# Chunk buffers, causal masks and the order of work at the mixing in a float32 retention and mixer kernel

## The edit

- The chunks of q, k and v have three buffers instead of two (`NQ = 3`); a chunk is loaded when the outputs of the chunk three before it are done. `prob` has one buffer instead of two.
- The constants hold one triangle of 128 x 128 and 8 decays for each row instead of 8 masks of 128 x 128, and the carry as 4 columns instead of 256. VectorE multiplies triangle and decays to the masks `causal` in SBUF. The small constants are loaded by ScalarE's queue, the identity and the output decays by SyncE's.
- Ahead of the loop two weight pieces are issued instead of three, and each later chunk is followed by one piece.
- `keys_values(0)` comes behind `outputs(0)`.
- In ScalarE's loop the split of z tile 0 moves from turn 11, ahead of the sines, to the end of turn 10, and that of tile 1 from turn 12 to the end of turn 11; VectorE's part of tile 0 moves from turn 12 to turn 11.
- On TensorE the last `theta` comes before the last two `turn_x`, and these lie between parts of `mix(0)`.

```diff
+C_TRI = 0
+C_SCORE = C_TRI + P
+C_KEY = C_SCORE + H
+C_CARRY = C_KEY + H
+C_QUARTER = C_CARRY + H // 2
+C_IDENT = C_QUARTER + 1
+C_OUT = C_IDENT + P
+N_CONST = C_OUT + DM
...
+        causal = sb("causal", [P, 2, 4 * P])
...
-            qkv_in = sb("qkv_in", [P, 2, 4 * DM], within=early)
-            prob = sb("prob", [P, 2, 2, 4 * P], within=early)
+            qkv_in = sb("qkv_in", [P, NQ, 4 * DM], within=early)
+            prob = sb("prob", [P, 2, 4 * P], within=early)
...
+        sb("beyond", [P, NQ * 4 * DM + 2 * 4 * P + 2 * DM + 3 * H * D // 2 + 8 * DM - 8 * S - 2 * N_TOK_B * PIECE])
...
             def load_chunk(g):
-                if g >= 2:
-                    sp.wait_ge(y_ready, g - 1)
-                sp.dma_start(qkv_in[:, g % 2, :], qkv[g]).then_inc(chunk_in[g % 2], 16)
+                if g >= NQ:
+                    sp.wait_ge(y_ready, g - NQ + 1)
+                if g == NQ:
+                    sp.wait_ge(kv_ready, 1)
+                sp.dma_start(qkv_in[:, g % NQ, :], qkv[g]).then_inc(chunk_in[g % NQ], 16)
...
             sp.dma_start(qkv_in[:, 0, 0:2 * DM], qkv[0, :, 0:2 * DM]).then_inc(first_qk_in, 16)
-            sp.dma_start(cst[:, C_MASK:C_OUT], consts[:, C_MASK:C_OUT]).then_inc(mask_in, 16)
             sp.dma_start(qkv_in[:, 0, 2 * DM:4 * DM], qkv[0, :, 2 * DM:4 * DM]).then_inc(chunk_in[0], 16)
-            sp.dma_start(cst[:, C_OUT:N_CONST], consts[:, C_OUT:N_CONST]).then_inc(const_in, 16)
+            sp.dma_start(cst[:, C_OUT:N_CONST], consts[:, C_OUT:N_CONST]).then_inc(decay_in, 16)
             load_chunk(1)
-            for i in range(NSTAGE):
+            for i in range(P_TOK_A):
                 load_piece(i)
-            piece = NSTAGE
+            piece = P_TOK_A
             for g in range(2, NG):
                 load_chunk(g)
...
+            act.dma_start(cst[:, 0:C_OUT], consts[:, 0:C_OUT]).then_inc(const_in, 16)
             act.wait_ge(const_in, 16)
             for g in range(NG + 2):
...
-                if g == NG - 1:
-
-                    act.wait_ge(y_ready, NG)
-                    act.wait_ge(zr_ready, NC)
-                    act.wait_ge(zi_ready, NC)
-                    z_high(0)
                 if g >= 2:
                     waves(g - 2)
...
                 if 1 <= g <= NG:
                     whole_turns(g - 1)
-                if g == NG:
+                if g == NG - 2:
+                    act.wait_ge(zr_ready, NC)
+                    act.wait_ge(zi_ready, NC)
+                    act.wait_ge(y_ready, NG - 1)
+                    z_high(0)
+                if g == NG - 1:
+                    act.wait_ge(y_ready, NG)
                     z_high(1)
...
             dve.memset(idle[:, :], 0.0).then_inc(idle_ready, 1)
-            dve.wait_ge(mask_in, 16)
+            dve.wait_ge(const_in, 16)
+            dve.tensor_tensor(causal[:, :, :].rearrange("p r (h t) -> p (r h) t", t=P), triangle, score_decay,
+                              ALU.mult).then_inc(causal_ready, 1)
+            dve.wait_ge(causal_ready, 1)
             weigh(0)
-            dve.wait_ge(const_in, 16)
+            dve.wait_ge(decay_in, 16)
...
-                if g == NG:
+                if g == NG - 1:
                     z_low(0)
...
             for g in range(NG):
-                if g % NC < NC - 1:
+                if g and g % NC < NC - 1:
                     keys_values(g)
                 outputs(g)
+                if g == 0:
+                    keys_values(0)
...
+            theta(NG - 1)
+            mix(0, range(0, 2))
             turn_x(NG - 2)
-            theta(NG - 1)
-            mix(0, range(0, J_A))
+            mix(0, range(2, 6))
             turn_x(NG - 1)
+            mix(0, range(6, J_A))
             mix(1, range(0, J_A))
```

More of the change, by code:

```diff
@@ L24 @@
 NSTAGE = 3
+NQ = 3
 TILES = 3
@@ L115, in bank @@
             return ps[:, n, :]
[L117 to L122, removed]
+        triangle = cst[:, C_TRI:C_SCORE].unsqueeze(1).to_broadcast([P, H, P])
+        score_decay = cst[:, C_SCORE:C_KEY].unsqueeze(2).to_broadcast([P, H, P])
+        key_decay = cst[:, C_KEY:C_CARRY].unsqueeze(2).to_broadcast([P, H, D])
+        carry = cst[:, C_CARRY:C_QUARTER].unsqueeze(2).to_broadcast([P, H // 2, D])
+        quarter = cst[:, C_QUARTER:C_IDENT]
+        ident = cst[:, C_IDENT:C_OUT]
+        out_decay = cst[:, C_OUT:N_CONST].rearrange("p (r n) -> p r n", r=2)
         def heads(ap):
@@ L166, in retention_mixer_mlp @@
         const_in = sem("const_in")
-        mask_in = sem("mask_in")
+        decay_in = sem("decay_in")
+        causal_ready = sem("causal_ready")
         first_qk_in = sem("first_qk_in")
-        chunk_in = [sem(f"chunk_in{i}") for i in range(2)]
+        chunk_in = [sem(f"chunk_in{i}") for i in range(NQ)]
         piece_in = [sem(f"piece_in{i}") for i in range(NSTAGE)]
@@ L279, in decay_keys @@
                 n = b * (NC - 1) + c
-                pool.wait_ge(chunk_in[g % 2], 16 * (g // 2 + 1))
+                pool.wait_ge(chunk_in[g % NQ], 16 * (g // NQ + 1))
                 if n >= 2:
                     pool.wait_ge(kv_ready, n - 1)
-                pool.tensor_tensor(heads(k_dec[:, n % 2, :]), heads(qkv_in[:, g % 2, 2 * DM:3 * DM]),
+                pool.tensor_tensor(heads(k_dec[:, n % 2, :]), heads(qkv_in[:, g % NQ, 2 * DM:3 * DM]),
                                    key_decay, ALU.mult).then_inc(key_ready, 1)
@@ L291, in carry_state @@
                 pool.wait_ge(state_ready, b * (NC - 1) + c)
-                pool.tensor_tensor(carried[:, :], state[:, g % 2, :], carry, ALU.mult).then_inc(carried_ready, 1)
+                pool.tensor_tensor(carried[:, :].rearrange("p (h d) -> p h d", d=D),
+                                   state[:, g % 2, :].rearrange("p (h d) -> p h d", d=D), carry,
+                                   ALU.mult).then_inc(carried_ready, 1)
             def z_low(n):
@@ L459, in weigh @@
                 dve.wait_ge(score_ready, g + 1)
-                dve.tensor_tensor(prob[:, g % 2, :, :], ps[:, BK_SCORE:BK_SCORE + 2, :], causal,
+                dve.tensor_tensor(prob[:, :, :], ps[:, BK_SCORE:BK_SCORE + 2, :], causal[:, :, :],
                                   ALU.mult).then_inc(prob_ready, 1)
@@ L615, in scores @@
                 if g:
-                    pe.wait_ge(chunk_in[g % 2], 16 * (g // 2 + 1))
+                    pe.wait_ge(chunk_in[g % NQ], 16 * (g // NQ + 1))
                     pe.wait_ge(prob_ready, g)
@@ L623, in scores @@
                         mm = pe.matmul(ps[:, BK_SCORE + r, i * P:(i + 1) * P],
-                                       qkv_in[rows, g % 2, DM + i * P:DM + (i + 1) * P],
-                                       qkv_in[rows, g % 2, i * P:(i + 1) * P], start=True, stop=True)
+                                       qkv_in[rows, g % NQ, DM + i * P:DM + (i + 1) * P],
+                                       qkv_in[rows, g % NQ, i * P:(i + 1) * P], start=True, stop=True)
                 mm.then_inc(score_ready, 1)
@@ L638, in keys_values @@
                                        k_dec[:, n % 2, h * D:(h + 1) * D],
-                                       qkv_in[:, g % 2, 3 * DM + h * D:3 * DM + (h + 1) * D],
+                                       qkv_in[:, g % NQ, 3 * DM + h * D:3 * DM + (h + 1) * D],
                                        start=True, stop=True, skip_group_check=True)
@@ L654, in outputs @@
                                       state[rows, g % 2, i * D:(i + 1) * D],
-                                      qkv_in[rows, g % 2, i * P:(i + 1) * P], start=i // 2 == 0, stop=False,
+                                      qkv_in[rows, g % NQ, i * P:(i + 1) * P], start=i // 2 == 0, stop=False,
                                       skip_group_check=True)
                 pe.wait_ge(prob_ready, g + 1)
-                pe.wait_ge(chunk_in[g % 2], 16 * (g // 2 + 1))
+                pe.wait_ge(chunk_in[g % NQ], 16 * (g // NQ + 1))
                 for r in range(2):
@@ L663, in outputs @@
                         mm = pe.matmul(ps[cols, BK_Y + r, i // 2 * P:(i // 2 + 1) * P],
-                                       qkv_in[:, g % 2, 3 * DM + h * D:3 * DM + (h + 1) * D],
-                                       prob[:, g % 2, r, i * P:(i + 1) * P], start=not c and i // 2 == 0,
+                                       qkv_in[:, g % NQ, 3 * DM + h * D:3 * DM + (h + 1) * D],
+                                       prob[:, r, i * P:(i + 1) * P], start=not c and i // 2 == 0,
                                        stop=True, skip_group_check=True)
@@ L834, in _constants @@
     c = np.zeros((P, N_CONST), np.float64)
-    mask = np.triu(np.ones((P, P)))[:, None, :] * (gamma[None, :] ** -(at[:, None] + 1.0))[:, :, None]
-    c[:, C_MASK:C_OUT] = mask.reshape(P, H * P)
+    c[:, C_TRI:C_SCORE] = np.triu(np.ones((P, P)))
+    c[:, C_SCORE:C_KEY] = gamma[None, :] ** -(at[:, None] + 1.0)
+    c[:, C_KEY:C_CARRY] = gamma[None, :] ** (P - 1.0 - at[:, None])
+    c[:, C_QUARTER] = np.pi / 2
```

(2 more changed lines are left out.)

## The program it belongs to

```python
def _attn_ref(q, k, v):                       # retention with a decay for each head
    gamma = 1.0 - 2.0 ** (-5.0 - np.arange(H, dtype=np.float32))
    scale = 1.0 / np.sqrt(D)
    for t in range(S):
        state = gamma[None, :, None, None] * state + np.einsum('bhd,bhe->bhde', k[:, :, t], v[:, :, t])
        y[:, :, t] = scale * np.einsum('bhd,bhde->bhe', q[:, :, t], state)

def _moe_ref(x, w_theta, w_tok_r, w_tok_i, w_ch):
    theta = x @ w_theta
    zr, zi = x * np.cos(theta), x * np.sin(theta)
    y = np.einsum('ts,bsd->btd', w_tok_r, zr) + np.einsum('ts,bsd->btd', w_tok_i, zi)
    u = x + y
    return u + np.maximum(u @ w_ch, 0.0)

def _moe2_ref(x, w_tok1, w_tok2, w_ch1, w_ch2):
    xt = x.transpose(0, 2, 1)
    u = x + (np.maximum(xt @ w_tok1, 0.0) @ w_tok2).transpose(0, 2, 1)
    return u + np.maximum(u @ w_ch1, 0.0) @ w_ch2
```

## The kernel as it stood

| | before |
|---|---|
| median of 3 runs | 473.44 us (472.64 to 476.13) |
| the profiled execution: its time, its span | 474.59 us, 472.7 us |
| TensorE busy (matmuls) | 453.4 us, 96% of the span |
| TensorE weight loads | 397.0 us, 84% |
| VectorE busy | 158.5 us, 34% |
| ScalarE busy | 104.3 us, 22% |
| GpSimd busy | 124.6 us, 26% |
| DMA read, written | 28.25 MB, 3.15 MB |
| mean granted clock of TensorE | 0.989 |

### Profiler output for the unedited kernel

The page is one execution under the profiler, slowest core; times in us unless marked ns, Lnnn a source line. Parts: engine busy times, 40 slices in busy tenths (PEclk is TensorE's granted clock), DMA queues, the critical chain, the costliest instruction groups (busy, mean ns, idle before and its releaser), DMA issues.

```text
span 472.7 us, 6204 instructions
## 1 busy us (share of the span) xinstructions
PE 453.4 (96%) x2748; PEld 397.0 (84%) x2748; DVE 158.5 (34%) x226; ACT 104.3 (22%) x157; POOL 124.6 (26%) x80
## 2 busy tenths in 40 slices
PE   4998999798999999999999999999999999999996
PEld 2786777697999999999988988888888888888885
DVE  1579988724411121033433521111311111311112
ACT  0346544642221202001222321111111111111110
POOL 1330232113515414179990892000000000000000
PEclk8899999989999999999999999999999999999999
DMA  8746645004200000014441000000200000200002
GB/s 292 297 166 265 265 162 200 1 0 134 89 1 1 0 1 0 1 45 150 163 134 44 1 0 1 0 1 0 89 1 0 1 0 0 90 0 1 0 0 90
DMA packets 8458, 31.79 MB, mean 67 GB/s; under 512 B 880, under 2 KB 1904, under 8 KB 7024
## 3 DMA queue, kind: packets, MB, share of 16 engines
q1 hardware_dynamic: 8432, 31.40, 18.4%
HBM read 28.25 MB, written 3.15 MB: 66 GB/s over the span
## 4 chain that ended last, share of the span: by engine, by line
PE 83%; DMA 5%; DVE 3%; issue 3%; ACT 3%; POOL 1%; SPq 0%; POOLq 0%; DVEq 0%; ACTq 0%
PE ps L606 80%; DMA qkv_in<-qkv 4%; DMA cst<-consts 2%; PE ps L756 1%; POOL k_dec L283 1%; PE ps L623 1%; DVE w_a L453 1%; ACT w_a L342 1%; PE ps L677 1%; DVE res L600 1%; ACT turn L366 0%; DVE res L479 0%; POOL carried L292 0%; ACT fold L362 0%; ACT z_split L371 0%
## 5 line engine op out<-in xcount | busy, mean ns | idle before, releaser
L606 PE MATMUL ps<-u,w_a 128*128 128x512 f32 x432 | 103.3, 389 | 0.0
L606 PEld LDWEIGHTS ps<-u,w_a 128*128 128x128 f32 x432 | 81.1, 188 | 16.8
L594 DVE SCALAR_TENSOR_TENSOR w_sq<-ps,w_sq 128x512 fp32r<-128x512 f32 x36 | 24.9, 692 | 156.7 <-ACT w_sq L434 156.7
L606 PE MATMUL ps<-w_a,z_split 128*128 128x384 f32 x384 | 68.0, 334 | 2.3 <-DVE z_split L510 2.3
L606 PEld LDWEIGHTS ps<-w_a,z_split 128*128 128x128 f32 x384 | 66.7, 188 | 2.6 <-issue 2.5
L434 ACT ACTIVATE w_sq<-ps 128x512 fp32r<-128x512 f32 x36 | 21.5, 598 | 168.1 <-PE ps L606 168.1
L606 PE MATMUL ps<-w_sq,z_split 128*128 128x512 f32 x216 | 51.9, 389 | 0.0
L606 PE MATMUL ps<-w_sq,w_b 128*128 128x512 f32 x216 | 51.4, 389 | 0.0
L606 PEld LDWEIGHTS ps<-w_sq,z_split 128*128 128x128 f32 x216 | 40.5, 188 | 8.4
L606 PEld LDWEIGHTS ps<-w_sq,w_b 128*128 128x128 f32 x216 | 40.5, 188 | 8.4
L606 PE MATMUL ps<-u,w_sq 128*128 128x384 f32 x192 | 35.0, 337 | 0.0
(11 more groups left out here) (66 smaller groups left out, 468.8 us busy)
## 6 DMA issues: line engine op xcount, KB each, us to landing
stage<-weights SPq DMA_DIRECT2D x28, 512.0 KB, 3.2
qkv_in<-qkv SPq DMA_DIRECT2D x11, 1024.0 KB, 5.6
cols_out<-res SPq DMA_DIRECT2D x12, 256.0 KB, 2.3
qkv_in<-qkv SPq DMA_DIRECT2D x2, 512.0 KB, 5.6
cst<-consts SPq DMA_DIRECT2D x1, 512.0 KB, 5.3
cst<-consts SPq DMA_DIRECT2D x1, 452.5 KB, 8.3
```

The lines of the kernel that those rows point to most:

```text
L594: dve.scalar_tensor_tensor(out=h2[:, f % 2, 1, :], in0=bank(BK_H2 + f % 4), scalar=0.0, in1=f32(h2[:, f % 2, 0, :]), op0=ALU.max, op1=ALU. ...
L606: mm = pe.matmul(dst, left(l), right(r), start=first and n == 0, stop=last and n == 2, skip_group_check=True)
```

## Expected

TensorE was taken to bound the kernel, with only its idle stretches before 110 us and lower-clock work recoverable. Start 3.0, loop 1.7 and mixing 4.3 us sum to 9.0 off 473.44: 464.4 us, range 460.8 to 468.5.

## Timing with the edit

Change in run time: -2.5%.

The changed kernel takes 462.06 us (median; 461.14 to 465.27) against 473.74 us of the kernel before (472.64 to 476.13): a ratio of 0.9745, 95% interval 0.9703 to 0.9787, or 11.7 us less.

The account below looks back on a forecast made before the run.

Parts of the forecast that it names:

- Mixing: At the mixing, matmuls of tile 0 put ahead of waits of 2.4 and 2.3 us recover 4.3 of 4.7 us.
- some tenths: At the mixing, what the clock may add to the 4.3 us gained from the waits.
- Start: Before the loop, some 0.6 MB less ahead of chunk 1 lands it near 11.4 us; scores(1) starts about 3.0 us earlier.
- Loop: In the retention loop, the third buffer should remove 3.4 us of score matmul waits; only 1.7 us counted.
- the third buffer gives each chunk a lead of nearly two turns: In the retention loop, this lead should take away the 3.4 us of waits of the score matmuls.
- the discount for VectorE: In the retention loop, VectorE busy 9.51 of 10 us, so only 1.7 of 3.4 us counted.
- The three terms: Start 3.0, retention loop 1.7 and mixing 4.3 us, summed to 9.0 us off 473.44.
- The counter-case: VectorE paces the loop, z_high delays the last theta some 4 us, late weights cancel the start: 474 us; within 1%: 0.10.

## Looking back

### Why the prediction was right, and where its steps were not

The forecast was 464.4 us (460.8 to 468.5), and the kernel took 462.06 us. The gain is 11.7 us, 9.0 were forecast. TensorE's idle stretches and its work at the lower clock in the first 110 us were what could be recovered, and 13.6 us of the span came from there, none from the other 363 us.

- **The main cause is the order of work on queues that run in order.** With the on-chip masks and the third buffer taken back out and only the new orders left (two weight pieces ahead of the loop instead of three, outputs(0) ahead of keys_values(0), matmuls of tile 0 in the gaps at the mixing), the kernel still gained 10.3 us (ratio 0.9787). The largest part is the mixing: with its old order put back into the changed kernel the time rose by 7.0 us, from 462.42 to 469.40.
- **Mixing, forecast 4.3 us, measured 6.25 us of the span.** The waits were read rightly: 4.7 us fell to 0.2. What was too small was the clock, for which I wrote "some tenths". Behind the gap of 2.4 us in the kernel before, the 12 matmuls of a theta group took 4.42 us instead of the 2.8 us of full speed, at a granted clock of 0.54 to 0.60. In the profiled pair the wait was 4.5 us of the gain and the clock 1.7. Over many executions the clock comes and goes: it fell behind this gap in four of the five profiles that have it, and not in the fifth. With two further matmuls put into the gap of the kernel before, the group took 2.84 us, but the time didn't fall (ratio 0.9984, interval 0.9957 to 1.0011); in that profile the clock fell behind the second gap instead.
- **Start, forecast 3.0 us, measured 4.4 us up to the second turn's scores.** The forecast counted the bytes ahead of chunk 1 (0.58 MB at 410 GB/s) and put it in at 11.4 us. It was in at 9.87: the DMA of chunk 1 was also issued 0.66 us earlier (2.13 instead of 2.79 us), with one load less ahead of it on SyncE; with the 1.4 us of the bytes some 1 us of the 3.1 isn't assigned. The forecast also had two transfers of 512 KB ahead of the constants; there are three (first half of chunk 0, masks, second half). And it gave the order of keys_values(0), which waits for the key decays behind these three, and outputs(0), which doesn't need them, no term of its own. Put back one after the other, that order moved the first theta by 2.5 us and the constants by 2.1 us. Over several executions the start is worth less, 2.7 us by the medians; in some executions of the changed kernel the clock falls in the waits up to its first theta, which is likely a part of this.
- **Loop, forecast 1.7 us, measured 3.1, by another cause than the one named.** Two steps failed. The first was "the third buffer gives each chunk a lead of nearly two turns, this takes away the waits". With two buffers in use the changed kernel took the same 462.13 us. What counts is that two weight pieces, not three, are issued ahead of the loop. With three, each chunk stood in SyncE's order behind a piece that waited for a split on VectorE, and the third buffer didn't help: the changed kernel with three buffers and three pieces first took 465.14 us, with 4.8 us of waits for chunks. The kernel before with two pieces first and its two buffers lost its 3.4 us of waits and gained 2.8 us. The second was the discount for VectorE, at 9.51 busy of 10 us. TensorE then ran 9.92 of 10 us beside a VectorE just as full. A busy share near 1 doesn't say that an engine sets the pace; the waits did, and they named the DMA. The forecast gave the number of pieces issued ahead no term, so that the loop got faster as forecast is luck as far as the cause goes. That the buffer is worth nothing is shown beside the on-chip masks; with the masks from memory the two-buffer kernel took 464.85 us and the three-buffer one 463.13, a difference that isn't clear of the noise.
- **The three terms were summed as if each stood alone.** That holds only once the loads are in their new order. In the kernel before, the order of the two first groups alone made the first theta 2 us earlier and gained nothing (ratio 0.9988, interval 0.9964 to 1.0012), for the waits for chunks grew from 3.4 to 5.7 us. I hadn't seen that, and the sum came out because the change did all three. All three terms were too low (3.0, 1.7 and 4.3 us against 4.4, 3.1 and 6.25 in the profiled pair), so that the forecast of 9.0 is nearer to the 11.7 us of the medians than to what the terms did.
- **The counter-case didn't come.** The split of z, now ahead of the last split of x on ScalarE, delayed nothing: the last theta follows the one before it directly.

### What to carry to other kernels

When a DMA queue carries two streams, look at what the entry ahead of a late load waits for, before adding a buffer: here one number in the order of issues did what a third 1 MB buffer did not. Judge an earlier start by the first group behind the loop, not by the first group that moves. And move matmuls that have to run anyway into gaps of TensorE of 2 us, as these can cost the clock of the work behind them as well as their own time; matmuls that do nothing but fill one of two such gaps gained nothing here.

### What the runs showed of the hardware

- After idle stretches of only 1.9 to 2.5 us TensorE ran at 1.2 GHz (granted clock 0.50 to 0.60) for some 3 to 4 us, and in other executions it did not. Behind the first gap at the mixing (2.4 us) the clock fell in four of five profiles, behind the second (2.34 us) in one of six. Ahead of the first theta it fell in waits of 1.9 and 2.5 us of two profiles and not in those of 1.7 and 1.8 us of three others. Near the start, in two profiles, it fell right behind a wait of 1.5 us at 8 us. The Trainium skill (TensorE: Matmul & The Clock Gate, "What's actually happening") says that activity is judged in a window that runs freely and isn't set off by the kernel. The spread of the executions fits that: the changed kernel took 460.74 to 465.0 us on one chip, at mean clocks of 1.00 down to 0.992.
- The load of ScalarE's function table took 1.28 us each time, and the next activation started right behind it (12.22 us, for a load at 10.93). The Trainium skill (ScalarE: Activation LUTs, "What ACT_TABLE_LOAD costs") gives the same for the load and adds a drain of about the same length to each switch; no drain shows here, and taking the load off the path was worth 1.1 us. A sine at the start also made the later load for the sines needless.
